# Polar factors of a complex linear-attention kernel: one reciprocal in place of two, the sign by bit operations, and more of the chain on ScalarE

## The chip, the cores and the metric

The kernel runs on one core of a Trainium2 chip. Time is device time in microseconds (us) of the whole program, and the median of several executions is compared. A profiled execution has a time of its own beside the span of its trace. The engines are PE (TensorE, matrix products), DVE (VectorE), ACT (ScalarE), POOL (GpSimd) and SP (SyncE, which issues most transfers). Each engine executes its own list of instructions strictly in order and waits for the others at semaphores, so an instruction that waits holds up all that stands behind it on its engine.

## The reference

Three stages follow one another: a gated linear recurrence with a complex decay per channel, a gated MLP behind an RMS norm, and an MLP with a maximum of three products. Cut to what matters:

```
mag = np.sqrt(a_re * a_re + a_im * a_im)
scale = np.minimum(mag, 0.999) / (mag + 1e-06)
a_re_n, a_im_n = (a_re * scale, a_im * scale)
for t in range(S):                         # S = 768 steps, 4 batches x 8 heads x 48 channels
    new_re = ar * S_re - ai * S_im
    new_im = ar * S_im + ai * S_re
    S_re, S_im = (new_re + kv, new_im)     # kv = outer product of k[t] and v[t]
    y[:, :, t] = np.einsum('bhd,bhde->bhe', q[:, :, t], S_re)

xn = x / np.sqrt(np.mean(x * x, axis=-1, keepdims=True) + 1e-06) * rms_g
x1 = (silu(xn @ w_gate) * (xn @ w_val)) @ w_out
h = np.maximum(np.maximum(x1 @ w1, x1 @ w2), x1 @ w3);  out = h @ w_out2
```

All data are fp32. The complex decay is used in polar form: its angle is summed over time, its magnitude min(mag, 0.999) * mag / (mag + 1e-6) is multiplied up over blocks of time.

## The kernel before, in words

The 3072 tokens are cut into 12 units of 256 tokens (two tiles of 128, `t` = 0 and 1). The program is software-pipelined by periods. Period `u` holds the attention of unit `u`, the polar factors of unit `u+1` (`polar` on every engine, and `polar_products`, which also runs on DVE), the first part of the gated MLP of unit `u-1` and the rest (`tail`) of the MLP of unit `u-2`. A last stage, `mlp2`, follows behind all periods. Polar factors are made in a prologue (unit 0) and in periods 0 to 10. Periods 3 to 10 are iterations of a loop; periods 0, 1, 2, 11 and later are written out. From period 2 to period 10 all parts are there at once: nine equal periods.

A period has 26 slots, 13 for each tile, and the order on every engine is fixed by them: for each slot the engine issues its MLP piece, its attention piece and then its polar piece (in the first slots of a tile ACT issues attention first). Nothing is scheduled by a planner; what stands in a slot is written in the code by slot numbers.

Attention of a tile: slots 0, 1, 2 (13, 14, 15) transpose Q, K and the doubled decays R on PE and copy them out of PSUM on ACT (line 433); the copy of one has to be done before PE makes the next, since all use the PSUM tile `pW`. Slot 3 makes a diagonal on ACT (line 444, eight small instructions). Slots 4 to 10 (17 to 23) are seven levels: 32 small matmuls on PE (line 796; 791 for the last), then one product of 96x1024 on DVE (line 642) that the next level on PE waits for, then a masked copy on DVE (line 647). POOL multiplies the decays up beside them (line 389). Slot 11 (24) makes the output, slot 12 (25) the state (lines 655 to 661).

MLP: PE makes gate and value for 12 blocks `f` in turn (18 matmuls of 128x256) and 9 more for the output; ACT takes Silu (`SG`, line 475), DVE multiplies (`HR`, line 699), ACT rounds (`h_hi`, line 479), DVE subtracts (`h_lo`, line 703), one step a slot. Slots 2 to 12 also hold the norm of the unit before (`normalise`) and `x_hi`, `x_lo` (lines 461, 693); the gate product of slot 13 waits for `x_lo`.

Polar of a unit, on tiles of 128x768 (`work` in the profile; AR, AI the parts of the decay, T1 to T3 scratch, R the decays, QL, KL the loaded q and k, QP, KP the rotated ones): the squares and their sum in slot 0, Sqrt on ACT in slot 3 (line 412, with a table load), four half-tile reciprocals on DVE in slots 4, 5, 8, 9 (line 537) with a Newton step for the magnitude (591, 593) in slots 6 and 10, three small steps in slot 11, a product of two denominators and its reciprocal, a tile at a time, in slots 12 to 14 (599, 547), the ratio for the half angle in 15 and 16 (602, 605), Arctan on ACT in 17, slope and sign and angle in 18 and 19, the decay in 20, the running angle on PE in 20 and 22 (lines 755, 756: two matmuls a tile), its whole turns taken off on DVE (563, 566), Sin, Sin of the half angle and its Square on ACT in 23, the cosine (572) and eight products with q and k (579, 628) on DVE in 24 and 25. `pol_v`, `pol_g` and `pol_a` count the finished steps of DVE's two lists and of ACT's.

PE's clock is granted at one of two levels, 1.2 or 2.4 GHz (0.5 and 1.00 in the profile's rows).

Of the kernel before, what the change touches and what calls it, by code (L numbers as in the profile page):

```python
# [63 lines left out]
def constants():  # L64
# [3 lines left out]
    for l in range(MASKED):  # L68
# [65 lines left out]
def attention_and_mlp1(nc, psum, shared, q, k, v, a_re, a_im, wg, wv, wo, rms_g, w1, w2, w3,  # L134
                       c_masks, c_eye, c_eye_band, c_tri, c_last, c_ones, c_keep, y_dram, x1_dram):
# [4 lines left out]
    with ExitStack() as mem:  # L140
# [135 lines left out]
        def _(sp):  # L276
# [43 lines left out]
            for dst, src in ((eye, c_eye), (eye_band, c_eye_band), (tri, c_tri), (last, c_last), (ones, c_ones)):  # L320
                sp.dma_start(dst[:], src).then_inc(const_in, 16)
# [12 lines left out]
            def batch(b, js):  # L334
                for j in js:
# [754 lines left out]
```

## Time and profile before

| | |
|---|---|
| median of 3 runs | 1460.63 us (1460.28 to 1464.58) |
| the profiled execution | 1460.01 us, span of its trace 1457.8 us |
| busy: PE, DVE, ACT, POOL | 1304.3, 997.7, 550.6, 148.5 us |
| mean granted PE clock | 0.963 |
| one of the nine equal periods | 88.7 us (the six windows below) |

The last sum of the polar work (line 569) starts at 1006.3 us of the span; what follows has none of it. Busy shares over the whole span mix these parts. So the rows below are from one period, period 6, and from the start of the program. The columns of the windows are, in this order, PE, PEld (PE's weight loads), DVE, ACT, POOL, the granted clock, and transfers.

### The profile page before, as it was taken

Reading aid. Unit: us, or ns where it says so; the run is one execution under the profiler, and the core shown is the slowest. Engines: PE = TensorE matmul, PEld = TensorE weight load, DVE = VectorE, ACT = ScalarE, POOL = GpSimd, SP = SyncE. Lnnn points to the kernel's source line nnn. Section 1 sums busy time; section 2 is a strip of 40 time slices with the busy share of each in tenths; the row PEclk is TensorE's granted clock in tenths of the full one; section 3 lists DMA queues with packets and bytes.
Section 4 is the critical chain, followed back from the end, with each engine's and each line's share of the span. In section 5 each row is a group of like instructions: output and inputs, shape, how many; then the busy total and the mean of one; then the engine's idle time right before and its main releaser. Section 6 shows DMA issues by size and latency. Waiting matters only on the chain. (4 is left out here: it accounts for less than half of the span.)

```text
span 1457.8 us, 33161 instructions
## 1 busy us (share of the span) xinstructions
PE 1304.3 (89%) x13192; PEld 1184.7 (81%) x13192; DVE 997.7 (68%) x1450; ACT 550.6 (38%) x1014; POOL 148.5 (10%) x211
## 2 busy tenths in 40 slices
PE   0879889998988889898989989889999999999999
PEld 0778778888878888888878878888999888888888
DVE  7697987979789697897969879697646242223222
ACT  2354244454344543444443344543425221222121
POOL 0174310101001010010100101010000000000000
PEclk9999999999999999999999999999999999999999
DMA  3703012120211203012030121201031200110100
GB/s 66 231 13 72 7 23 51 38 52 18 55 20 39 51 18 72 7 34 51 19 71 7 39 45 39 51 18 29 8 125 35 66 12 32 44 43 0 43 22 22
DMA packets 159735, 61.46 MB, mean 42 GB/s; under 512 B 128624, under 2 KB 157680, under 8 KB 159600
## 3 DMA queue, kind: packets, MB, share of 16 engines
q1 hardware_dynamic: 156144, 54.68, 15.1%
q10 hardware_dynamic: 3456, 4.72, 0.9%
q8 instruction: 117, 1.92, 0.6%
q14 instruction: 18, 0.15, 0.0%
HBM read 45.23 MB, written 14.16 MB: 41 GB/s over the span
## 5 line engine op out<-in xcount | busy, mean ns | idle before, releaser
L796 PEld LDWEIGHTS psum<-QK_T 96*64 96x64 f32 x4608 | 152.5, 143 | 103.3 <-DVE QK_T L642 63.8
L796 PE MATMUL psum<-QK_T 96*64 96x32 f32 x4608 | 168.5, 228 | 70.0 <-DVE QK_T L642 69.0
L1044 PE MATMUL psum<-wg_hi,w_hi 128*128 128x512 f32 x648 | 201.5, 393 | 3.2 <-DVE wg_hi L1009 3.2
L1044 PEld LDWEIGHTS psum<-wg_hi,w_hi 128*128 128x128 f32 x648 | 122.8, 190 | 28.8 <-DVE wg_hi L1009 3.4
L1015 DVE TENSOR_TENSOR max<-max,psum 128x512 f32<-128x512 f32 x36 | 24.7, 687 | 177.4 <-ACT max L978 177.4
L849 PE MATMUL psum<-x_hi,wv_hi 128*128 128x256 f32 x432 | 135.9, 315 | 0.0
L849 PE MATMUL psum<-x_hi,wg_hi 128*128 128x256 f32 x432 | 135.4, 313 | 0.3 <-DVE x_lo L693 0.2
L864 PE MATMUL psum<-h_hi,wo_hi 128*128 128x256 f32 x432 | 129.7, 300 | 1.6 <-DVE h_lo L703 1.4
L703 DVE TENSOR_TENSOR h_lo<-HR,h_hi 128x256 fp32r<-128x256 f32 x144 | 69.8, 485 | 84.3 <-ACT h_hi L479 84.3
L1044 PE MATMUL psum<-wg_hi,w_lo 128*128 128x512 f32 x324 | 127.1, 392 | 0.0
L849 PE MATMUL psum<-x_hi,wv_lo 128*128 128x256 f32 x432 | 126.7, 293 | 0.0
L849 PE MATMUL psum<-x_lo,wv_hi 128*128 128x256 f32 x432 | 126.2, 292 | 0.0
L864 PE MATMUL psum<-h_lo,wo_hi 128*128 128x256 f32 x432 | 125.9, 291 | 0.0
L864 PE MATMUL psum<-h_hi,wo_lo 128*128 128x256 f32 x432 | 125.3, 290 | 0.0
L475 ACT ACTIVATE SG<-psum 128x256 f32<-128x256 f32 x144 | 54.6, 379 | 187.2 <-PE psum L849 186.7
L849 PE MATMUL psum<-x_hi,wg_lo 128*128 128x256 f32 x432 | 124.5, 288 | 0.0
L849 PE MATMUL psum<-x_lo,wg_hi 128*128 128x256 f32 x432 | 124.2, 288 | 0.0
L479 ACT ACTIVATE h_hi<-HR 128x256 fp32r<-128x256 f32 x144 | 59.3, 412 | 157.5 <-DVE HR L699 157.5
L389 POOL TENSOR_TENSOR work<-RT 96x512 f32<-96x512 f32 x24 | 25.1, 1046 | 842.5 <-ACT RT L433 842.5
L775 PE MATMUL psum<-eye,work 128*96 128x128 f32 x576 | 77.1, 278 | 18.9 <-DVE work L628 18.2
L642 DVE TENSOR_TENSOR QK_T<-QK_T,work 96x1024 f32<-96x1024 f32 x72 | 89.5, 1244 | 4.1 <-PE psum L796 4.1
L642 DVE TENSOR_TENSOR QK_T<-QK_T,TOT 96x1024 f32<-96x1024 f32 x72 | 87.9, 1221 | 4.5 <-PE psum L796 2.7
(132 smaller groups left out, 3002.9 us busy)
## 6 DMA issues: line engine op xcount, KB each, us to landing
work<-in_a_re SPq DMA_DIRECT2D x24, 192.0 KB, 3.0
work<-in_a_im SPq DMA_DIRECT2D x24, 192.0 KB, 3.5
work<-in_q SPq DMA_DIRECT2D x24, 192.0 KB, 3.3
work<-in_k SPq DMA_DIRECT2D x24, 192.0 KB, 3.9
work<-in_v SPq DMA_DIRECT2D x24, 192.0 KB, 3.7
y_dram<-Y SPq DMA_DIRECT2D x48, 96.0 KB, 2.1
X<-y_dram SPq DMA_DIRECT2D x12, 384.0 KB, 4.0
x_dram<-X SPq DMA_DIRECT2D x12, 384.0 KB, 2.5
```

The source lines that it names most:

```text
L389: tt(TOT[l + 1].rearrange("p h n -> p (h n)"), tot[:, :, 0], tot[:, :, 1], ALU.mult).then_inc(totals, 1)
L475: nc.scalar.activation(SG[:, f % 2, :], pG[:, f % 2, 0:UT], ACT.Silu).then_inc(silu_done, 1)
L479: nc.scalar.activation(h_hi[:, f % 2, :], HR[:, f % 2, :], ACT.Copy).then_inc(hh_done, 1)
L642: tt(scaled_halves(l), scaled_halves(l), totals_of_other_half(l), ALU.mult).then_inc(scaled, 1)
L703: tt(h_lo[:, f % 2, :], HR[:, f % 2, :], h_hi[:, f % 2, :].bitcast(f32), ALU.subtract).then_inc(hl_done, 1)
L775: last_ = nc.tensor.transpose(pW[0:D2, h // 4, (h % 4) * P:(h % 4 + 1) * P], src, eye[:])
L796: m = mm(pL[cols, l % 2, h * HALF:(h + 1) * HALF].rearrange("p (n x) -> p n x", x=x), KT[:, h, cols], QT[:, h, cols].rearrange("p (n two x ...
L849: m = mm(pG[:, f % 2, o:o + UT], w[:, c, cols], x[:, c, :], start=(n == 0), stop=(n == 3 * KC - 1))
L864: m = mm(o, w[:, f, cols], x[:, f % 2, :], start=(f == 0 and n == 0 and c != 1), stop=(f == NF - 1 and n == 2), skip_group_check=True)
L1015: tt(M[:, j % 2, :], M[:, j % 2, :], pH[:, 3 * (j % 2) + 1, :], ALU.max).then_inc(max_done, 1)
L1044: m = mm(pH[:, 3 * (j % 2) + b, :], w, x[:, c, :], start=(n == 0), stop=(n == 3 * KC - 1))
```

## The change

Only the polar factors change. On DVE, the two chains of reciprocals (one of the magnitude, one of a product of two denominators) become one: with m the root from ACT's table, x = |a_re| + m, the reciprocal of (m + 1e-6) * x is taken once, in four half-tiles in slots 4, 6, 9 and 11, and multiplied by x for one denominator and by m + 1e-6 for the other. A Newton correction of m (`V_CORR`) is added to both, and the reciprocal of x is refined by `V_ERR` and `V_RDEN`. The sign of a_re goes into a_im by a bitwise AND and XOR (`V_SIGN`, int32 views), the half turn is kept as 0 or 0.5 (`V_FLIP`). ACT takes over the square of a_re (slot 0), |a_re| (slot 1), the square of m (slot 3), 1 - 1e-6 * (...) (slot 14), the addition that rounds the angle to whole turns (slots 20, 22), and the cosine as Sin of a right angle less the angle's magnitude. Sqrt moves from slot 3 to slot 2. The first products of q and k go from slot 20 to slot 16, the running angle is ready in slot 18. S1 and S2 are views of QP and KP of tile 0. `polar_products` is gone, and all its steps count on `pol_v`. A constant of 128x1 is loaded in addition.

On ACT (slots 2 to 4 of period 2), before: R's copy (433, 449 in the changed code), h_hi (479, 495), a square for the norm (467, 483), Silu (475, 491), diagonal (444, 460), Sqrt (412, 416), square of m (420).

```order
L433 ACTIVATE RT<-psum 96x1024
L479 ACTIVATE h_hi<-HR 128x256
L467 ACTIVATE X<-X 128x768
L475 ACTIVATE SG<-psum 128x256
L444 ACTIVATE work<-eye_band,DG 128x64 x8
L412 ACT_TABLE_LOAD
L412 ACTIVATE work<-work 128x768
L479 ACTIVATE h_hi<-HR 128x256
```

The same place in the changed kernel:

```order
L449 ACTIVATE RT<-psum 96x1024
L495 ACTIVATE h_hi<-HR 128x256
L483 ACTIVATE X<-X 128x768
L416 ACT_TABLE_LOAD
L416 ACTIVATE work<-work 128x768
L491 ACT_TABLE_LOAD
L491 ACTIVATE SG<-psum 128x256
L460 ACTIVATE work<-eye_band,DG 128x64 x8
L420 ACTIVATE work<-work 128x768
L495 ACTIVATE h_hi<-HR 128x256
```

Sqrt and with it both table loads now stand ahead of the Silu of slot 3, and the square of m behind the diagonal. Ahead of these rows a square (410) and a magnitude (413) are new in slots 0 and 1.

On DVE (slots 13 to 17 of period 2), before: the second reciprocal and the ratio, between them HR (699) and h_lo (703), up to the first level product (642).

```order
L599 TENSOR_TENSOR work<-work 128x384
L547 RECIPROCAL work<-work 128x384
L599 TENSOR_TENSOR work<-work 128x384
L547 RECIPROCAL work<-work 128x384
L699 TENSOR_TENSOR HR<-SG,psum 128x256
L602 TENSOR_TENSOR work<-work 128x768
L703 TENSOR_TENSOR h_lo<-HR,h_hi 128x256
L605 TENSOR_TENSOR work<-work 128x768
L699 TENSOR_TENSOR HR<-SG,psum 128x256
L642 TENSOR_TENSOR QK_T<-QK_T,RT 96x2x512
```

The same place in the changed kernel (HR is 684, h_lo 688, the level product 627):

```order
L575 SCALAR_TENSOR_TENSOR work<-work 128x768
L576 SCALAR_TENSOR_TENSOR work<-work 128x768
L579 TENSOR_TENSOR work<-work 128x768
L581 TENSOR_TENSOR work<-work 128x768
L684 TENSOR_TENSOR HR<-SG,psum 128x256
L584 SCALAR_TENSOR_TENSOR work<-work 128x768
L586 SCALAR_TENSOR_TENSOR work<-work 128x768
L688 TENSOR_TENSOR h_lo<-HR,h_hi 128x256
L589 TENSOR_TENSOR work<-work 128x768
L591 TENSOR_TENSOR X<-work 128x768
L684 TENSOR_TENSOR HR<-SG,psum 128x256
L627 TENSOR_TENSOR QK_T<-QK_T,RT 96x2x512
```

The reciprocals are gone from this place; between the first HR and the level product there are now four full-width steps where there were two.

The diff, cut to the lists of ACT and DVE (the removed lines of DVE stand above as `polar` and `polar_products`):

```diff
@@ scalar: polar
-                    wait(act, pol_g, G_ALL * u)
+                    wait(act, pol_v, V_ALL * u)
+                    nc.scalar.activation(T1[:], AR[:], ACT.Square).then_inc(pol_a, 1)
                     nc.scalar.activation(T2[:], AI[:], ACT.Square).then_inc(pol_a, 1)
-                if slot == 3:
+                if slot == 1:
+                    nc.scalar.activation(T3[:], AR[:], ACT.Abs).then_inc(pol_a, 1)
+                if slot == 2:
                     act.wait_ge(pol_v, V_ALL * u + V_POWER)
                     nc.scalar.activation(T2[:], T1[:], ACT.Sqrt).then_inc(pol_a, 1)
+                if slot == 3:
+                    act.wait_ge(pol_a, A_ALL * u + A_SQRT)
+                    wait(act, tr_ready, 8 * u - 6)
+                    nc.scalar.activation(S2[:], T2[:], ACT.Square).then_inc(pol_a, 1)
+                if slot == 14:
+                    act.wait_ge(pol_v, V_ALL * u + V_CORR)
+                    nc.scalar.activation(S2[:], S2[:], ACT.Copy, scale=-EPS, bias=1.0).then_inc(pol_a, 1)
                 if slot == 17:
-                    act.wait_ge(pol_g, G_ALL * u + G_RATIO)
-                    nc.scalar.activation(T3[:], T3[:], ACT.Arctan, scale=2.0).then_inc(pol_a, 1)
+                    act.wait_ge(pol_v, V_ALL * u + V_RATIO)
+                    nc.scalar.activation(T3[:], S1[:], ACT.Arctan).then_inc(pol_a, 1)
+                if slot in (20, 22):
+                    t = (slot - 20) // 2
+                    act.wait_ge(pol_v, V_ALL * u + V_DECAY)
+                    act.wait_ge(phase_sum, TPU * u + t + 1)
+                    nc.scalar.activation(T2[:, t, :], pW[:, t, 0:HD], ACT.Copy, bias=ROUND).then_inc(pol_a, 1)
                 if slot == 23:
                     act.wait_ge(pol_v, V_ALL * u + V_FRAC1)
-                    nc.scalar.activation(T2[:], FR[:], ACT.Sin, scale=2 * SIN_PI).then_inc(pol_a, 1)
-                    nc.scalar.activation(T1[:], FR[:], ACT.Sin, scale=SIN_PI).then_inc(pol_a, 1)
-                    act.wait_ge(pol_a, A_ALL * u + A_HALFSIN)
-                    nc.scalar.activation(T1[:], T1[:], ACT.Square).then_inc(pol_a, 1)
+                    nc.scalar.activation(T2[:], FR[:], ACT.Sin, scale=-2 * SIN_PI).then_inc(pol_a, 1)
+                    nc.scalar.activation(T1[:], FR[:], ACT.Abs).then_inc(pol_a, 1)
+                    act.wait_ge(pol_a, A_ALL * u + A_ABSFRAC)
+                    nc.scalar.activation(T1[:], T1[:], ACT.Sin, scale=-2 * SIN_PI, bias=right_angle[:]).then_inc(pol_a, 1)
@@ vector: polar (the whole list, without the waits on its own earlier steps)
+                if slot == 0:
+                    act_done(A_SQIM)
+                    stt(AI.bitcast(i32), AR.bitcast(i32), SIGN, AI.bitcast(i32), ALU.bitwise_and, ALU.bitwise_xor).then_inc(pol_v, 1)
+                if slot == 1:
                     stt(T1[:], T1[:], 2.0 ** -110, T2[:], ALU.max, ALU.add).then_inc(pol_v, 1)
+                if slot == 2:
+                    act_done(A_ABS)
+                    ts(AR[:], AR.bitcast(i32), 0, 0.5, ALU.is_lt, ALU.mult).then_inc(pol_v, 1)
+                if slot == 3:
+                    act_done(A_SQRT)
+                    tt(T3[:], T3[:], T2[:], ALU.add).then_inc(pol_v, 1)
+                    stt(S1[:], T2[:], EPS, T3[:], ALU.add, ALU.mult).then_inc(pol_v, 1)
+                if slot in (4, 6, 9, 11):
+                    nc.vector.reciprocal(S1[:, t, cols], S1[:, t, cols]).then_inc(pol_v, 1)
+                if slot == 11:
+                    act_done(A_SQROOT)
+                    tt(T1[:], T1[:], S2[:], ALU.subtract).then_inc(pol_v, 1)
+                if slot == 12:
+                    tt(S2[:], S1[:], T3[:], ALU.mult).then_inc(pol_v, 1)
+                if slot == 13:
+                    stt(T1[:], T1[:], 0.5, S2[:], ALU.mult, ALU.mult).then_inc(pol_v, 1)
+                    stt(S1[:], T2[:], EPS, S1[:], ALU.add, ALU.mult).then_inc(pol_v, 1)
+                if slot == 14:
+                    tt(T3[:], T3[:], T1[:], ALU.add).then_inc(pol_v, 1)
+                    tt(T2[:], T2[:], T1[:], ALU.add).then_inc(pol_v, 1)
+                if slot == 15:
+                    stt(T1[:], T3[:], -1.0, S1[:], ALU.mult, ALU.mult).then_inc(pol_v, 1)
+                    stt(S1[:], T1[:], 2.0, S1[:], ALU.add, ALU.mult).then_inc(pol_v, 1)
+                if slot == 16:
+                    tt(S1[:], S1[:], AI[:], ALU.mult).then_inc(pol_v, 1)
+                    tt(QK, QL.rearrange("p t x -> p (t x)"), KL.rearrange("p t x -> p (t x)"), ALU.mult).then_inc(pol_v, 1)
+                if slot == 18:
+                    act_done(A_ATAN)
+                    stt(T3[:], T3[:], 1.0 / PI, AR[:], ALU.mult, ALU.add).then_inc(pol_v, 1)
+                    stt(Rw, T2[:], float(np.float32(0.999)), S2[:], ALU.min, ALU.mult).then_inc(pol_v, 1)
+                if slot == 19:
+                    tt(QL[:], QL[:], Rw, ALU.mult).then_inc(pol_v, 1)
+                if slot in (20, 22):
+                    act_done((A_TURN0, A_TURN1)[t])
+                    stt(FR[:, t, :], T2[:, t, :], ROUND, pW[:, t, 0:HD], ALU.subtract, ALU.subtract).then_inc(pol_v, 1)
+                if slot == 21:
                     nc.vector.tensor_reduce(DG[:], QK.rearrange("p (n d) -> p n d", d=D), mybir.AxisListType.X, ALU.add).then_inc(pol_v, 1)
+                if slot in (24, 25):
+                    act_done(A_COS)
                     for dst, src in ((QP, QL), (KP, KL)):
                         tt(dst[:, t, :, 0:D], heads(src)[:, t], heads(T1)[:, t], ALU.mult).then_inc(pol_v, 1)
+                        tt(dst[:, t, :, D:D2], heads(src)[:, t], heads(T2)[:, t], ALU.mult).then_inc(pol_v, 1)
@@ sync: load_a waits for V_THETA (slot 18) instead of G_THETA (slot 19); tensor: the same for the running angle
```

## Rows read from the trace of the kernel before

**Rows 1.** The page's first part, all engines: busy us (share of the span) xinstructions.
```profile
PE 1304.3 (89%) x13192; PEld 1184.7 (81%) x13192; DVE 997.7 (68%) x1450; ACT 550.6 (38%) x1014; POOL 148.5 (10%) x211
```

**Rows 2.** Stretches of one period: from:to length, busy (x) by engine, clock.
```profile
574.36:586.49 12.13, 11.28 (x117) 10.89 (x115) 5.33 (x9) 10.99 (x22) 3.18 (x7) 1.00 0.60 128
586.49:607.83 21.34, 17.87 (x245) 16.23 (x245) 20.59 (x31) 6.31 (x10) 0.00 (x0) 0.89 0.01 2
607.83:617.69 9.86, 9.86 (x106) 9.16 (x107) 8.29 (x16) 3.30 (x6) 0.00 (x0) 0.89 0.09 22
617.69:627.91 10.22, 9.91 (x106) 9.47 (x104) 9.85 (x10) 7.87 (x18) 3.62 (x5) 1.00 0.12 40
627.91:650.50 22.59, 20.11 (x256) 17.65 (x257) 20.79 (x33) 5.35 (x10) 1.69 (x3) 0.92 0.18 36
650.50:663.10 12.60, 10.43 (x120) 9.66 (x119) 8.66 (x17) 4.68 (x8) 0.00 (x0) 1.00 0.10 21
```

**Rows 3.** Timeline of ACT, slots 0 to 4: start us, us, line, operation [idle before].
```profile
574.36 1.02 ACT L433 ACTIVATE QK_T<-psum 96x1024 f32<-96x1024 f32 x1 [5.00 <-PE psum L775]
...
579.42 1.02 ACT L433 ACTIVATE RT<-psum 96x1024 f32<-96x1024 f32 x1 [1.08 <-PE psum L775]
...
583.67 1.28 ACT L412 ACT_TABLE_LOAD   x1
...
585.72 0.40 ACT L479 ACTIVATE h_hi<-HR 128x256 fp32r<-128x256 f32 x1
```

**Rows 4.** Timeline of DVE, slot 4 of the same period.
```profile
586.15 0.43 DVE L703 TENSOR_TENSOR h_lo<-HR,h_hi 128x256 fp32r<-128x256 f32 x1 [2.93 <-ACT h_hi L479]
...
588.15 1.32 DVE L537 RECIPROCAL work<-work 128x192 f32<-128x192 f32 x1
```

**Rows 5.** Timeline of PE, slots 5, 10, 11, then 23 and 24.
```profile
587.76 1.13 PE L796 MATMUL psum<-QK_T 96*64 96x32 f32 x32 [2.12 <-DVE QK_T L642]
...
606.17 1.60 PE L791 MATMUL psum<-QK_T 96*64 96x64 f32 x16 [1.90 <-DVE QK_T L642]
...
610.99 0.83 PE L805 MATMUL psum<-eye,QK_T 96*128 96x96 f32 x8
...
649.00 1.15 PE L791 MATMUL psum<-QK_T 96*64 96x64 f32 x16
...
653.29 0.28 PE L864 MATMUL psum<-h_hi,wo_lo 128*128 128x256 f32 x1
653.41 0.82 PE L805 MATMUL psum<-eye,QK_T 96*128 96x96 f32 x8
```

**Rows 6.** Timeline of DVE, slots 12 to 17.
```profile
618.27 2.55 DVE L547 RECIPROCAL work<-work 128x384 f32<-128x384 f32 x1
...
624.12 0.42 DVE L699 TENSOR_TENSOR HR<-SG,psum 128x256 f32<-128x256 f32 x1 [0.30 <-ACT SG L475]
624.46 1.37 DVE L602 TENSOR_TENSOR work<-work 128x768 f32<-128x768 f32 x1
```

**Rows 7.** Two lines of DVE: duration ns min/median/max, first and last start, forms.
```profile
L537 DVE RECIPROCAL work<-work x48: 1295/1341/1354, 12.1 to 962.4; 128x192 f32<-128x192 f32 x48
...
L605 DVE TENSOR_TENSOR work<-work x12: 958/1149/2645, 29.2 to 981.1; 128x768 f32<-128x768 f32 x12
```

**Rows 8.** Timeline of PE (first row) and DVE, slots 17 to 22.
```profile
629.26 1.12 PE L796 MATMUL psum<-QK_T 96*64 96x32 f32 x32 [1.66 <-DVE QK_T L642]
...
638.51 1.22 DVE L642 TENSOR_TENSOR QK_T<-QK_T,work 96x1024 f32<-96x1024 f32 x1
...
649.10 0.56 DVE L563 TENSOR_SCALAR work<-psum 128x384 f32<-128x384 f32 x1 [1.53 <-PE psum L756]
```

**Rows 9.** Timeline of DVE in the prologue.
```profile
33.91 0.95 DVE L614 TENSOR_TENSOR work<-work 128x768 f32<-128x768 f32 x1
...
38.02 0.56 DVE L563 TENSOR_SCALAR work<-psum 128x384 f32<-128x384 f32 x1 [2.29 <-PE psum L756]
...
46.58 1.03 DVE L579 TENSOR_TENSOR work<-work 128x384 f32<-128x384 f32 x2
```

More of the change, by code:

```diff
@@ L77, in constants @@
         "c_tri": (s[:, None] <= s[None, :]).astype(np.float32),
-        "c_last": last,
+        "c_last": -last,
+        "c_right_angle": np.full((P, 1), PI / 2, np.float32),
         "c_ones": np.ones((P, P), np.float32),
@@ L162, in attention_and_mlp1 @@
         QP, KP = (row(n, 2).rearrange("p (t h d) -> p t h d", t=TPU, h=H) for n in (10, 12))
+        S1, S2 = (x[:, 0, :, :].rearrange("p h d -> p (h d)").rearrange("p (t x) -> p t x", t=TPU) for x in (QP, KP))
         KS = row(14).rearrange("p (h d) -> p h d", h=H)
@@ L319, in _ @@
             sp.dma_start(masks[:], c_masks).then_inc(const_in, 16)
-            for dst, src in ((eye, c_eye), (eye_band, c_eye_band), (tri, c_tri), (last, c_last), (ones, c_ones)):
+            for dst, src in ((eye, c_eye), (eye_band, c_eye_band), (tri, c_tri), (last, c_last), (right_angle, c_right_angle), (ones, c_ones)):
                 sp.dma_start(dst[:], src).then_inc(const_in, 16)
@@ L528, in done, with act_done @@
                     dve.wait_ge(pol_v, V_ALL * u + step)
+                def act_done(step):
+                    dve.wait_ge(pol_a, A_ALL * u + step)
                 if slot == 0:
[L530 to L531 removed]
+                    act_done(A_SQIM)
+                    stt(AI.bitcast(i32), AR.bitcast(i32), SIGN, AI.bitcast(i32), ALU.bitwise_and, ALU.bitwise_xor).then_inc(pol_v, 1)
+                if slot == 1:
@@ L532, in polar @@
                     stt(T1[:], T1[:], 2.0 ** -110, T2[:], ALU.max, ALU.add).then_inc(pol_v, 1)
-                if slot in (4, 5, 8, 9):
-                    t, half = divmod((4, 5, 8, 9).index(slot), 2)
+                if slot == 2:
[4 more added lines that the diff above has]
+                    tt(T3[:], T3[:], T2[:], ALU.add).then_inc(pol_v, 1)
+                    done(V_DEN0)
+                    wait(dve, tr_ready, 8 * u - 7)
+                    stt(S1[:], T2[:], EPS, T3[:], ALU.add, ALU.mult).then_inc(pol_v, 1)
@@ L535, in polar @@
+                if slot in (4, 6, 9, 11):
+                    t, half = divmod((4, 6, 9, 11).index(slot), 2)
                     cols = slice(half * HD // 2, (half + 1) * HD // 2)
-                    dve.wait_ge(pol_a, A_ALL * u + A_SQRT)
-                    nc.vector.reciprocal(T3[:, t, cols], T2[:, t, cols]).then_inc(pol_v, 1)
+                    done(V_PROD)
+                    nc.vector.reciprocal(S1[:, t, cols], S1[:, t, cols]).then_inc(pol_v, 1)
                 if slot == 11:
-                    dve.wait_ge(pol_g, G_ALL * u + G_MAG1)
@@ L723, in part @@
                     if do["polar"]:
-                        polar_in_order(u + 1, slot)
-            def polar_in_order(u, slot):
-                if slot == 0:
-                    polar_products(u, slot)
-                polar(u, slot)
-                if slot != 0:
-                    polar_products(u, slot)
+                        polar(u + 1, slot)
             nc.vector.memset(pL[:, 1, :], 0.0).then_inc(cleared, 1)
             dve.wait_ge(cleared, 4)
-            dve.wait_ge(const_in, 16 * 7)
+            dve.wait_ge(const_in, 16 * 8)
             for slot in range(SLOTS):
-                polar_in_order(0, slot)
+                polar(0, slot)
             periods(part, dve.Fori)
@@ L748, in polar @@
                     t = (slot - 20) // 2
-                    pe.wait_ge(pol_g, G_ALL * u + G_THETA)
+                    pe.wait_ge(pol_v, V_ALL * u + V_THETA)
                     if t == 0:
-                        wait(pe, pol_v, V_ALL * u)
                         wait(pe, tr_copied, 8 * u - 1)
```

126 lines of the change are left out of this document (27 added, 99 removed).

## The prediction

> **What bounds the kernel now.** I read the page's first part, then one period cut into six stretches, then the timelines of ACT, DVE and PE inside them, and last the start of the program. By the page PE is busy 1304.3 us, DVE 997.7 and ACT 550.6 [rows 1]: over the whole span ACT seems half empty. The stretches say otherwise, and the reader is to see three things in them [rows 2]. In slots 0 to 3 ACT is busy 10.99 of 12.13 us while DVE has 5.33: here ACT sets the end. In slots 4 to 9, 13 to 16 and 17 to 22 DVE is busy 20.59 of 21.34, 9.85 of 10.22 and 20.79 of 22.59. In slots 10 to 12 and 23 to 25 PE sets the pace; it is busy 9.86 of 9.86 in the former. Where DVE sets the pace, PE idles ahead of a level: 2.12 before slot 5 and 1.90 before slot 10 [rows 5], 1.66 before slot 18 [rows 8], each released by DVE's level product. So work taken from DVE pays only in the stretches that DVE ends, and work given to ACT costs in the first stretch.
>
> The sum is made for one of the nine equal periods (88.74 us by [rows 2]), times nine, with the start by itself. Periods from 11 on have no polar work and get nothing.
>
> **Slots 0 to 4: +2.9 us a period.** DVE waits 2.93 for ACT's h_hi, which ends at 586.12, and goes on with h_lo and the level product [rows 3, 4]. The table load and the Sqrt in front of h_hi take from 583.67 to 585.72, 2.05 together [rows 3], so a wide activation takes 2.05 - 1.28 = 0.77. The change puts four things ahead of this h_hi. The square of a_re comes between the copies of Q and K: K's copy is 0.77 later, and R's, which PE feeds, an estimated 0.6. The magnitude of a_re fits into the 1.08 that ACT idles before R's copy, and costs nothing. The second table load, which stood behind h_hi, now stands before Silu of slot 3: +1.28. The square of m stands behind the diagonal: +0.77. Together h_hi is 0.6 + 1.28 + 0.77 = 2.65 later. On DVE the late Silu is followed by HR, two steps of the norm and two dependent wide steps (DEN0 and PROD, some 0.97 each), which end about 0.25 after h_hi. The level product of slot 4 is then 2.9 late, and PE's wait of 2.12 grows to some 4.7. Bounds: 2.2 where R's copy isn't late at all and DVE's two steps end in time; 3.4 where the magnitude doesn't fit. I take 2.9, since each part but the 0.6 is a row's duration. In DVE's idle time of this stretch (12.13 less 5.33) hides the bitwise sign step: even at twice the 0.95 of a wide step [rows 9] it ends before anybody waits for it; without that cover it would cost its 0.95. Sin with a bias tensor, the comparison for the half turn and the fourth new activation (slot 14, between K's and R's copies) hide in idle time of their engines likewise, and the constant's transfer comes once, at the start.
>
> The table load's row is 1.28, and Sqrt starts 0.02 after it [rows 3]. The Trainium skill ("ScalarE: Activation LUTs", What ACT_TABLE_LOAD costs) gives 1283 ns for the load and about as much again for a drain, 2.66 us in all. The load's own time agrees, the drain is not to be seen in this row. By the page's total, this stretch would be 1.4 later, +12.4 us over nine periods, 1474 in all; I go by the row.
>
> **Slots 4 to 12: -2.65.** DVE loses in slots 4 to 9 one pair of Newton steps of half width (2 x 0.55, as the 0.56 of L563 [rows 8]) and one of four half-tile reciprocals (1.32 [rows 4], 1.34 in the median [rows 7]), which goes to slot 11: 2.4 less. Half of that is used: in slots 5 and 7 PE, with the mean's matmul and the clock at half for a part of the stretch (0.89 granted in the mean [rows 2]), would be next to be late, so -1.2. PE's wait before slot 10 then falls from 1.90 to 0.7. What followed on that wait is a piece at half clock: the 16 matmuls took 1.60 at 606.17 and 1.15 at 649.00, where no wait stood before them [rows 5]. From there to the output's transposes it is 4.82 (606.17 to 610.99), and 4.41 in the other tile (649.00 to 653.41), though with 9 more matmuls there, at 0.12 each (653.29 to 653.41): without the half clock 4.41 - 1.08 = 3.33, 1.45 less. The reciprocal and small steps now in slot 11 lie beside PE's stretch. Bounds: -1.2 if the clock stays at half, -3.2 if slots 5 and 7 let all but 0.65 through.
>
> **Slots 13 to 16: +1.8.** Two dependent reciprocals of 2.55 go [rows 6], and still this gets longer. HR of slot 15 at 624.12 already waits 0.30 for Silu [rows 6], which PE and R's copy set, not DVE. Up to there the five wide steps of the new chain (4.8) fit in place of 6.3, and the gain is idle time. Between that HR and the level product at 627.91 two wide steps stood in 3.79 us [rows 2, 6]; now there are four (ERR, RDEN, RATIO and the product of q and k, which came from slot 20). Two more at 0.95 [rows 9], without 0.1 of overlap, are +1.8, and PE's wait of 1.66 before slot 18 grows to some 3.4. Bounds: 1.6, where Silu comes a little earlier; 2.7, where both cost 1.37 as L602 does here [rows 6].
>
> Why 1.37: beside these steps POOL is busy 3.62 of the 10.22 [rows 2], and L605 takes 1149 ns in the median and 2645 at worst where its least is 958; the one-input reciprocal L537 stays within 1295 to 1354 [rows 7]. The Trainium skill ("SBUF — State Buffer", Who interferes with whom) says that a DVE instruction with two SBUF inputs contends with a POOL instruction that reads SBUF, one with a single input doesn't; the trace agrees. It speaks against the change, which puts two-input steps for one-input ones here; by it this stretch would go to its bound 2.7, +8 us over nine periods, 1469.
>
> **Slots 17 to 22: -1.0.** About 5 us of DVE's work go (the slope's and the sign's steps, the turns' rounding, the product moved out, a wide step in slot 17). Little of it is time: behind the longer wait PE runs at half clock in slots 17 and 18 (0.92 granted [rows 2]) and becomes the later one there, and in slots 20 and 22 DVE now waits for PE's running angle and then ACT's rounding, a hop of 0.5 to 0.6 each, where it waited 1.53 for PE alone in slot 22 [rows 8]. The level product at 638.51, 10.6 after that of slot 17 [rows 2, 8], would come at 9.7 and slot 23 at 21.6 for 22.59. Bounds: 0, and -2.5, half of the 5 us.
>
> **Slots 23 to 25: 0.** PE sets the time here; the cosine's step that leaves DVE (0.55) lies beside it.
>
> A period: 2.9 - 2.65 + 1.8 - 1.0 = +1.05; nine: +9.4.
>
> **The start: -8.6.** In the prologue nothing hides DVE. The angle is ready at 34.86 (L614 [rows 9]). Now: from the root, at 12.1 (where the first reciprocal begins [rows 7]), two wide steps 1.95, four reciprocals 5.15, nine wide steps 8.7, Arctan 0.84 and the angle 0.95: 29.7. The first product comes at 46.58 [rows 9]; less 5.1, and 0.5 more for the cosine's step, it is 41.0, or -5.6. Periods 0 and 1, without a full MLP on PE, should give 1.7 and 1.3 of DVE's saving of some 8 us a unit. Bounds: -4, if only the prologue gains and the loading of weights gives 1.6 back; -12, with twice as much in the two periods.
>
> The profiled execution took 1460.0; + 9.4 - 8.6 gives 1460.8. The median of the runs is 0.6 above it: 1461.4.
>
> **The rivals.** First, ACT's additions hide (faster). For it: ACT is busy 38% of the span [rows 1], and a wait of 2.93 [rows 4] can be nearly all late ordering that another order of waits takes up. Then the first term is 0, and a period is -2.65 + 1.8 - 1.0 = -1.85: 1460.6 - 16.7 - 8.6 = 1435. Against it: 10.99 of 12.13 busy, and the wait's own releaser is the engine that gets the work. If DVE's whole 8 us came back in each period, the end would be some 1380; PE, busy 79.5 of 88.74 in the period's stretches, forbids most of that.
>
> Second, PE's clock isn't given back (slower). Its wait before slot 5 doubles and that before slot 18 as well; PE may then run at 1.2 GHz as long as now or longer, in slots 10 and 11 too. Then the second term is its bound -1.2 and the fourth -0.5: 2.9 - 1.2 + 1.8 - 0.5 = +3.0 a period, +27; 1460.6 + 27 - 8.6 = 1479. It decides from the point where PE's wait before slot 10 stays over about 1.5. For it: the granted clock of 0.89 after the wait of 2.12. Against it: slots 13 to 16 and 23 to 25 are at 1.00 [rows 2] with PE fed.
>
> Third, the change doesn't do what it says: the bitwise step slow, or ACT's rounding waiting for more than PE. It would be seen in slot 0 or 20, cost up to 1 us a period there, and is within the other two cases' prices.
>
> **How the numbers follow.** What a measurement here can tell from no change is about 0.3%, 4.4 us. The forecast has 0.48: its own terms move by one or two us a period, so of that 0.25 lies within 0.3%, 0.10 faster, 0.13 slower. The hidden ACT work has 0.27, all faster. The clock has 0.25, all slower. So faster 0.37, same 0.25, slower 0.38. The lower bounds of all terms give 2.2 - 3.2 + 1.6 - 2.5 = -1.9 and 1431, the upper ones 3.4 - 1.2 + 2.7 = +4.9 and 1500. For 8 in 10 I take 1437 to 1484, which reaches into both rivals.
>
> **What would show it.** In the period of the changed kernel: the level product of slot 4 comes some 2.9 later after Q's copy, and PE idles about 4.7 before slot 5; PE's matmuls of slot 10 take 1.15, not 1.60; DVE idles 1.5 or more before HR of slot 15, and four wide steps follow it; slots 17 to 22 take about 21.6; DVE's busy time falls by some 90 us with hardly any change of the span; the prologue's first product starts near 41. A first stretch of the old length would make the forecast wrong on the fast side, half clock in slots 10 and 11 on the slow one.

## The result, and the profile after

The changed kernel takes 1490.04 us (median of 4 runs, 1483.59 to 1493.00) against 1460.80 for the kernel before; the ratio of the two is 1.0189, 95% interval 1.0147 to 1.0230. It is slower by 29 us, outside the forecast range of 1437 to 1484. The profiled execution took 1493.0, its span is 1491.1 (before: 1457.8), and the mean granted clock fell from 0.963 to 0.937. The page's first part, as in [rows 1]:

```profile
PE 1332.8 (89%) x13192; PEld 1210.6 (81%) x13192; DVE 916.0 (61%) x1342; ACT 598.0 (40%) x1086; POOL 151.8 (10%) x211
```

DVE lost 82 us of work, where some 90 were foreseen, and ACT took on 47. PE is busy 28.5 us longer with the same 13192 matmuls: they ran slower. The six windows of a period whose length is near the mean (period 7; columns as in [rows 2]):

```profile
680.83:696.38 15.55, 12.38 (x117) 11.96 (x116) 7.97 (x13) 14.61 (x26) 3.25 (x7) 0.92 0.46 98
696.38:717.48 21.10, 18.97 (x249) 17.36 (x250) 18.57 (x28) 5.01 (x8) 0.00 (x0) 0.84 0.01 2
717.48:725.87 8.39, 8.39 (x104) 7.68 (x103) 7.08 (x13) 3.30 (x6) 0.00 (x0) 1.00 0.10 25
725.87:737.93 12.06, 10.12 (x105) 9.47 (x103) 10.11 (x14) 10.15 (x20) 5.34 (x7) 1.00 0.10 34
737.93:760.13 22.20, 20.90 (x256) 18.42 (x257) 16.03 (x25) 4.67 (x10) 0.09 (x1) 0.85 0.19 37
760.13:772.39 12.26, 10.49 (x121) 9.72 (x120) 7.24 (x15) 4.78 (x9) 0.00 (x0) 1.00 0.09 21
```

The first stretch is 3.4 longer than in [rows 2], the fourth 1.8. In the second and the fifth DVE now has 2.5 and 6.2 us of idle time, and they are hardly shorter: the clock there is 0.84 and 0.85. ACT (its first row and the eight from the table load on) and then DVE in the first stretch, to be held beside [rows 3, 4]:

```profile
680.83 1.02 ACT L449 ACTIVATE QK_T<-psum 96x1024 f32<-96x1024 f32 x1 [5.64 <-PE psum L749]
...
689.08 1.28 ACT L416 ACT_TABLE_LOAD   x1
690.37 0.84 ACT L416 ACTIVATE work<-work 128x768 f32<-128x768 f32 x1
691.23 1.28 ACT L491 ACT_TABLE_LOAD   x1
692.53 0.38 ACT L491 ACTIVATE SG<-psum 128x256 f32<-128x256 f32 x1
692.81 2.01 ACT L460 ACTIVATE work<-eye_band,DG 128x64 f32<-128x64 f32 x8
694.72 0.83 ACT L420 ACTIVATE work<-work 128x768 f32<-128x768 f32 x1
695.45 0.41 ACT L495 ACTIVATE h_hi<-HR 128x256 fp32r<-128x256 f32 x1
```

```profile
695.16 0.96 DVE L561 SCALAR_TENSOR_TENSOR work<-work 128x768 f32<-128x768 f32 x1
696.04 0.42 DVE L688 TENSOR_TENSOR h_lo<-HR,h_hi 128x256 fp32r<-128x256 f32 x1
696.38 1.22 DVE L627 TENSOR_TENSOR QK_T<-QK_T,RT 96x1024 f32<-96x1024 f32 x1
```

From Q's copy to h_hi it is 14.62, where [rows 3] have 11.36. About 0.5 of this is half clock in the first 2.4 us of the stretch (0.92 in the mean); in periods 2 to 5 and 8, which have little or none of it there, h_hi comes at 14.1 to 14.2. ACT is busy for all but 0.94 of the stretch, and h_lo follows DVE's PROD (L561) without a gap. PE's waits of the same period, ahead of slots 0, 5, 10 and 18 (as in [rows 5, 8]), and a window of 6.5 us behind the second:

```profile
679.29 1.50 PE L749 MATMUL psum<-eye,work 128*96 128x128 f32 x8 [2.10 <-DVE work L613]
...
697.65 1.92 PE L770 MATMUL psum<-QK_T 96*64 96x32 f32 x32 [4.43 <-DVE QK_T L627]
...
715.82 1.14 PE L765 MATMUL psum<-QK_T 96*64 96x64 f32 x16 [0.70 <-DVE QK_T L627]
...
739.19 1.92 PE L770 MATMUL psum<-QK_T 96*64 96x32 f32 x32 [2.71 <-DVE QK_T L627]
```

```profile
697.50:704.00 6.50, 6.35 (x66) 5.64 (x68) 4.65 (x8) 1.92 (x3) 0.00 (x0) 0.52 0.01 3
```

The wait before slot 5 went from 2.12 to 4.43, that before slot 18 from 1.66 to 2.71, and the one before slot 10 from 1.90 to 0.70. All of PE's idle time in a period grew by 1.3 us (9.2 to 10.5 on the mean of periods 2 to 9); the other 1.8 of the 3.04 by which a period is longer is PE's busy time. Where the longer waits stand PE runs at 1.2 GHz for about 6.8 us afterwards in most periods, where it was mostly 3.4 in the kernel before. By the trace, half clock takes 14.3 us of a period on the mean, 9.0 before. While PE is slow DVE waits for it; these are DVE's waits between the level products of slots 5 and 6, 2.36 in all, where period 6 of the kernel before has 0.54:

```profile
703.32 0.42 DVE L656 TENSOR_SCALAR X<-psum 128x256 f32<-128x256 f32 x1 [1.85 <-PE psum L811]
...
704.59 1.22 DVE L627 TENSOR_TENSOR QK_T<-QK_T,work 96x1024 f32<-96x1024 f32 x1 [0.51 <-PE psum L770]
```

The six stretches of all kernels of this study follow, as means over periods 2 to 9, from the starts of Q's copies and of the level products of slots 4, 10, 17 and 23; "half" is the time at 1.2 GHz in a period, added up from windows of 0.5 us. Each row is from one profiled execution; that of "before, filled" took 13 us more than its kernel's median, the others lie within 5 us of theirs. The kernels' names are explained in the next section.

| kernel | 0-3 | 4-9 | 10-12 | 13-16 | 17-22 | 23-25 | period | half |
|---|---|---|---|---|---|---|---|---|
| before | 12.27 | 21.48 | 9.29 | 10.17 | 22.75 | 12.27 | 88.23 | 9.0 |
| changed | 15.27 | 21.18 | 8.39 | 12.04 | 21.89 | 12.50 | 91.27 | 14.3 |
| Sqrt later | 12.92 | 20.74 | 8.39 | 12.03 | 21.33 | 12.83 | 88.24 | 9.6 |
| one step | 15.15 | 21.22 | 8.39 | 9.95 | 20.92 | 12.73 | 88.35 | 9.7 |
| PE filled | 15.28 | 19.10 | 8.38 | 12.04 | 20.40 | 12.44 | 87.63 | 2.1 |
| square alone | 15.34 | 21.33 | 8.39 | 12.04 | 22.11 | 12.46 | 91.67 | 15.9 |
| both orders | 12.77 | 20.80 | 8.39 | 9.94 | 21.21 | 12.26 | 85.36 | 5.9 |
| both, filled | 12.86 | 20.38 | 8.38 | 9.95 | 20.86 | 12.44 | 84.87 | 0.7 |
| before, Sqrt early | 13.55 | 22.57 | 9.12 | 10.17 | 22.75 | 12.19 | 90.34 | 11.5 |
| before, filled | 12.92 | 20.74 | 9.61 | 10.17 | 23.21 | 12.50 | 89.15 | 5.6 |

### The profile page after: what moved, and what is told of

Read it like the earlier page. It is cut to its first block and busy times, and to the rows that moved or that the text cites. A ratio compares the mean times of both kernels' runs of the same rounds, so it can differ in the third digit from the quotient of the medians.

```text
span 1491.1 us, 32947 instructions
## 1 busy us (share of the span) xinstructions
PE 1332.8 (89%) x13192; PEld 1210.6 (81%) x13192; DVE 916.0 (61%) x1342; ACT 598.0 (40%) x1086; POOL 151.8 (10%) x211
## 5 line engine op out<-in xcount | busy, mean ns | idle before, releaser
L770 PEld LDWEIGHTS psum<-QK_T 96*64 96x64 f32 x4608 | 164.3, 152 | 115.7 <-DVE QK_T L627 87.5
L770 PE MATMUL psum<-QK_T 96*64 96x32 f32 x4608 | 180.7, 235 | 82.5 <-DVE QK_T L627 81.9
L684 DVE TENSOR_TENSOR HR<-SG,psum 128x256 f32<-128x256 f32 x144 | 58.8, 408 | 82.0 <-ACT SG L491 81.6
```

The source lines that it names most:

```text
L684: tt(HR[:, f % 2, :], SG[:, f % 2, :], pG[:, f % 2, UT:2 * UT], ALU.mult).then_inc(h_raw, 1)
L770: m = mm(pL[cols, l % 2, h * HALF:(h + 1) * HALF].rearrange("p (n x) -> p n x", x=x), KT[:, h, cols], QT[:, h, cols].rearrange("p (n two x ...
```

## The experiments

**Sqrt later.** The changed kernel with ACT's order of slots 2 to 4 undone:

```diff
 ACT
-                if slot == 2:    # Sqrt
+                if slot == 3:
-                if slot == 3:    # square of m
+                if slot == 4:
 DVE
-                if slot == 3:    # DEN0, PROD
+                if slot == 4:
-                if slot in (4, 6, 9, 11):    # reciprocals
+                if slot in (5, 6, 9, 11):
```

> The changed kernel with Sqrt back in slot 3 behind the diagonal, the square of m in slot 4 behind h_hi, and DVE's two steps on them (DEN0, PROD) in slot 4 behind the level product (first reciprocal in slot 5). Theory 'ACT's order in slots 0 to 4, and through PE's longer wait the clock': h_hi of slot 4 comes 1.28 + 0.75 = 2 us earlier, the stretch from Q's copy to the level product falls from 15.3 to about 13.2, PE's wait before slot 5 from 4.4 to about 2.4, and the half clock behind it from 6.5 to 3.4 us; a period 2 to 3 us shorter, 1463 to 1472 in all against 1490. Rival 'the four new ACT steps cost by their mere busy time, wherever they stand': the same work is done, no more than 0.5 us a period, 1486 to 1490. Rival 'the clock falls by itself, whatever the waits are': the stretch is 2 us shorter but half clock lasts as long as now (18 to 20 us a period), 1472 to 1478.

It took 1461.94 (12 runs; ratio to the kernel before 1.0008, 0.9994 to 1.0023), 28 us less than the changed kernel. The windows of slots 0 to 3 and 4 to 9 in its period 7:

```profile
659.58:672.54 12.96, 12.09 (x117) 11.67 (x116) 6.13 (x11) 12.58 (x24) 3.53 (x7) 0.93 0.53 112
672.54:693.31 20.77, 18.02 (x249) 16.32 (x250) 20.26 (x30) 7.04 (x11) 0.00 (x0) 0.92 0.01 2
```

PE's waits before slots 5 and 18 of the same period:

```profile
673.81 1.12 PE L770 MATMUL psum<-QK_T 96*64 96x32 f32 x32 [2.14 <-DVE QK_T L627]
...
715.01 1.19 PE L770 MATMUL psum<-QK_T 96*64 96x32 f32 x32 [2.71 <-DVE QK_T L627]
```

The first stretch is 2.3 shorter on the mean, PE's wait before slot 5 is 2.14, and half clock behind it lasts 3.4 us. The median is 1 us under the theory's range. ACT executes the same instructions, so their mere busy time was not the cost. And half clock fell with the wait: the mean of 14.3 us a period fell to 9.6, so the clock doesn't fall by itself (the 18 to 20 of the expectation was too high for the mean of the changed kernel). But the wait before slot 18 is as long as in the changed kernel, 2.71, and half clock behind it lasts 3.4 us in each of periods 2 to 9, where it was 5.5 on the mean: the length of the wait just ahead is not all that sets it, and what else does stays open.

**Square alone.** Only the square of m moves to slot 4; Sqrt, DEN0 and PROD stay.

> The changed kernel with the square of m alone moved from slot 3 to slot 4 behind h_hi; Sqrt, DEN0 and PROD stay. Theory 'ACT's table load and DVE's two steps both end late': h_hi ends 0.75 earlier, but DVE's PROD ends as late as before (at present 0.1 to 0.2 after h_hi), so the level product of slot 4 comes 0 to 0.2 earlier: stretch from Q's copy 15.1 to 15.3, 1485 to 1490. Rival 'ACT alone sets it': 0.75 a period in this stretch (14.5), 1478 to 1483.

1493.08 (4 runs; 1.0207, 1.0178 to 1.0236): nothing gained, 3 us over the theory's range and 10 over the rival's. Its ACT row of h_hi, and DVE's rows behind it:

```profile
606.34 0.40 ACT L495 ACTIVATE h_hi<-HR 128x256 fp32r<-128x256 f32 x1
```

```profile
606.79 0.96 DVE L561 SCALAR_TENSOR_TENSOR work<-work 128x768 f32<-128x768 f32 x1
607.66 0.42 DVE L688 TENSOR_TENSOR h_lo<-HR,h_hi 128x256 fp32r<-128x256 f32 x1
```

h_hi is done at 606.74, and h_lo starts at 607.66 behind PROD. The late Silu ties ACT and DVE together, and both have to be moved, as the run above did.

**One step.** ERR and RDEN go to slot 14, where DVE waits for Silu, RATIO to slot 15, the product of q and k to slot 17 behind the level product:

```diff
-                if slot == 15:
                     done(V_MAG)      # ERR, RDEN: now the end of slot 14
...
-                if slot == 16:
+                if slot == 15:
                     done(V_RDEN)     # RATIO
...
+                if slot == 17:
                     dve.wait_ge(qk_in, 64 * u + 64)     # product of q and k
```

> The changed kernel with ERR and RDEN in slot 14, where DVE waits for Silu, RATIO in 15 and the product of q and k in slot 17 behind the level product: one wide step in place of four between the HR of slot 15 and the level product of slot 17. Theory 'late steps between HR and the level product': the stretch from tile 1's Q copy to that level product falls from 12.04 to about 9.8, PE's wait before slot 18 from 2.7 to about 1, the half clock behind it shortens or goes; in period 0, where these steps take up to 2.65 each, 3 to 5 us; 2.2 to 3 us a period, 1460 to 1470 in all. Rival 'the stretch is set by Silu and PE': less than 0.7 us a period, 1483 to 1490.

1457.49 (12 runs; 0.9970, 0.9953 to 0.9986), 32.5 less than the changed kernel: the theory's way, and 2.5 us under its range. Slots 13 to 16 and 17 to 22 of its period 6:

```profile
619.70:629.65 9.95, 9.82 (x105) 9.39 (x103) 9.19 (x12) 8.38 (x19) 3.36 (x5) 1.00 0.12 41
629.65:650.50 20.85, 18.58 (x256) 16.14 (x257) 16.73 (x26) 6.33 (x12) 2.59 (x2) 1.00 0.20 39
```

PE's waits before slots 18 and 20:

```profile
630.92 1.13 PE L770 MATMUL psum<-QK_T 96*64 96x32 f32 x32 [1.40 <-DVE QK_T L627]
...
637.65 1.12 PE L770 MATMUL psum<-QK_T 96*64 96x32 f32 x32 [0.96 <-DVE QK_T L627]
```

Two microseconds go in the stretch itself, and 1.0 more behind it: PE's wait before slot 18 is now 1.40 (the 1.0 of the forecast stands before slot 20), and the clock stays at 1.00.

**PE filled.** The changed kernel with products that nobody reads behind PE's pieces of slots 4 and 17:

```diff
+                    if do["attention"] and do["tail"] and slot in (4, 17):
+                        pe.wait_ge(tr_copied, 4 * (TPU * u + slot // 13) + 3)
+                        for _ in range(14 if slot == 4 else 8):
+                            mm(pW[:, 1, 0:P], ones[:], tri[:], start=True, stop=True)
```

> The changed kernel with 14 additional products of 128x128 on PE behind its piece of slot 4 and 8 behind that of slot 17 (from period 2 on), 3.7 and 2.1 us at full clock, written where nobody reads: PE's waits of 4.4 and 2.7 before slots 5 and 18 are filled with work that nobody needs. Theory 'PE's longer waits lengthen the half clock': half clock behind both places goes (13 us a period less at 1.2 GHz), slots 4 to 10 take 19 to 20 in place of 21.2, slots 17 to 23 20.5 to 21.3 in place of 21.9; 2 to 3.5 us a period, 1458 to 1472 in all, though PE does more. Rival 'PE's waits cost only themselves': the same or slower, 1490 to 1500.

1461.53 (12 runs; 0.9992, 0.9975 to 1.0009): 28.5 us less than the changed kernel, though PE does more and no wait of ACT or DVE was touched. Slots 4 to 9 and 17 to 22 of its period 5:

```profile
501.61:520.19 18.58, 16.38 (x249) 15.04 (x250) 18.32 (x28) 5.01 (x8) 0.00 (x0) 1.00 0.01 2
...
540.65:561.05 20.40, 18.91 (x260) 16.29 (x259) 15.95 (x25) 4.67 (x10) 0.10 (x1) 1.00 0.21 40
```

The additional products of slot 4, and PE's wait behind them:

```profile
498.27 3.29 PE L871 MATMUL psum<-tri,ones 128*128 128x128 f32 x28
502.88 1.12 PE L770 MATMUL psum<-QK_T 96*64 96x32 f32 x32 [1.32 <-DVE QK_T L627]
```

They leave 1.32 of the wait of 4.43 (each product shows as two matmuls), and half clock goes from 14.3 to 2.1 us a period. At full clock slots 4 to 9 take 18.6 in place of 21.1, and DVE is busy 18.32 of it: here DVE's lighter load is the time. The whole loss against the kernel before can thus be undone at either end, by ACT's order or by PE's clock.

**Before, filled.** The same products, 7 and 5, in the kernel before.

> The kernel before with additional products of 128x128 on PE, 7 behind its piece of slot 4 and 5 behind that of slot 17 (1.9 and 1.3 us, from period 2 on), where it waits 2.1 and 1.7. Theory 'half clock is a cost of its own': of the 9.0 us a period at half clock 5 to 7 go; slots 4 to 10 are then set by DVE (busy 20.6 of 21.3) and gain under 0.7, slots 10 to 13 keep theirs, slots 17 to 23 gain up to 0.5: 0 to 1.2 us a period, 1450 to 1460: little, since here DVE and not the clock sets the pace. Rival 'the clock alone makes the difference between the two kernels': as much as in the changed kernel, 3 us a period, 1432 or less.

1463.07 (13 runs; 1.0015, 1.0000 to 1.0031): no gain, over the 1450 to 1460 of the theory and far from the rival's 1432. The profiled execution took 1475.9, the longest of them. Slots 4 to 9 and 17 to 22 of its period 5:

```profile
508.82:529.45 20.63, 17.27 (x256) 15.61 (x255) 20.42 (x32) 6.31 (x10) 0.00 (x0) 1.00 0.01 2
...
548.04:571.88 23.84, 21.07 (x264) 18.27 (x263) 20.79 (x33) 5.35 (x10) 1.69 (x3) 0.93 0.18 34
```

At full clock the first stretch falls by 0.7 only, since DVE is busy 20.42 of 20.63. The second grows by 1.2, still with 3.4 us of half clock; in periods 3, 7 and 8, where it has none, it takes 22.6 as before. In these two stretches the half clock of the kernel before thus lay mostly in DVE's shadow. It did not in slots 10 to 12, where PE sets the pace: they take 8.4 at full clock and 9.7 to 9.9 with 1.6 to 3.3 us of half clock (kernel before, periods 2 to 9). The execution with additional products also takes about 1 us more in slots 0 to 3 of periods 4 to 9 than the kernel before in most of its periods (13.1 for 12.1), in four of them with a gap of 0.75 on PE in slot 0 for which the trace shows no releaser; so the missing gain in the whole is not explained by DVE alone.

**Before, Sqrt early.** One line of the kernel before (`if slot == 3` becomes `if slot == 2` at ACT's Sqrt); no instruction is added.

> The kernel before with nothing but Sqrt moved on ACT from slot 3 to slot 2, so that both table loads stand ahead of Silu of slot 3 as in the changed kernel; no instruction is added. Theory 'the place of the table loads costs, not the amount of work': h_hi of slot 4 comes 1.28 later, the stretch from Q's copy to the level product grows from 12.3 to about 13.6 and PE's wait before slot 5 from 2.1 to 3.4; 1.3 us a period and up to 1.2 more where half clock lasts longer, ten periods: 1473 to 1485 against 1460. Rival 'ACT's idle time takes it up': under 0.4 us a period, 1460 to 1464.

1484.57 (5 runs; 1.0166, 1.0142 to 1.0191): 24 us for the place of two table loads. The windows of slots 0 to 12 of its periods 7 and 9, and PE's wait in the former:

```profile
675.55:689.10 13.55, 11.27 (x117) 10.88 (x115) 5.26 (x10) 12.30 (x23) 3.05 (x7) 1.00 0.55 115
689.10:710.86 21.76, 17.99 (x249) 16.55 (x250) 20.60 (x32) 5.01 (x8) 0.00 (x0) 0.92 0.01 2
710.86:719.26 8.40, 8.40 (x104) 7.70 (x103) 8.23 (x16) 3.31 (x6) 0.00 (x0) 1.00 0.11 25
...
856.94:870.50 13.56, 11.28 (x117) 10.89 (x115) 5.25 (x10) 12.30 (x23) 3.06 (x7) 1.00 0.53 114
870.50:893.23 22.73, 19.35 (x245) 17.68 (x246) 20.68 (x31) 5.00 (x8) 0.00 (x0) 0.83 0.01 1
893.23:903.12 9.89, 9.89 (x106) 9.19 (x107) 8.33 (x16) 3.30 (x6) 0.00 (x0) 0.88 0.09 22
```

```profile
690.37 1.57 PE L796 MATMUL psum<-QK_T 96*64 96x32 f32 x32 [3.55 <-DVE QK_T L642]
```

The first stretch grew by the 1.28 of one load. The wait before slot 5 is 3.55 in both periods; behind it half clock lasts 3.4 us in the one and 6.8 in the other, which has a further 3.4 in slots 10 and 11 and is 2.5 longer for it. In this kernel and in the changed one the same code is thus long or short by what the clock does: behind a wait of 3.54 period 8 has 10.2 us of half clock and takes 92.5.

**Weights elsewhere.** In periods 0 and 1 ACT and POOL split the weights into a rounded part and a rest. In this run of the changed kernel slots 13 to 17 of period 0 are left out of that, the blocks go to the other slots (`if period == 0 and PREP <= slot <= PREP + 4: return []`).

> The changed kernel, in which no weights are split in slots 13 to 17 of period 0 (ACT's rounding and POOL's subtraction of these blocks go to the other slots of periods 0 and 1). Theory 'POOL's subtractions stretch DVE's two-input steps there': ERR, RDEN, RATIO and the product of q and k of period 0 take about 0.95 each in place of 1.64, 2.64, 2.64 and 1.75, the stretch from tile 1's Q copy to the level product of slot 17 falls from 12.9 to 8.5 to 10, PE's wait of 5.3 before slot 18 by as much; with the clock behind it 3 to 6 us at the start and nothing in later periods, 1484 to 1487 against 1490. Rival 'the steps are long for another reason, or the split collides with other steps as much': less than 1.5 us at the start.

In the changed kernel DVE's RDEN and RATIO of period 0 are these:

```profile
88.33 2.64 DVE L586 SCALAR_TENSOR_TENSOR work<-work 128x768 f32<-128x768 f32 x1
91.00 2.64 DVE L589 TENSOR_TENSOR work<-work 128x768 f32<-128x768 f32 x1
```

With the split elsewhere, they and the level product of slot 18:

```profile
85.01 0.96 DVE L588 SCALAR_TENSOR_TENSOR work<-work 128x768 f32<-128x768 f32 x1
86.00 0.96 DVE L591 TENSOR_TENSOR work<-work 128x768 f32<-128x768 f32 x1
...
91.45 4.67 DVE L629 TENSOR_TENSOR QK_T<-QK_T,work 96x1024 f32<-96x1024 f32 x1 [0.58 <-PE psum L772]
```

The stretch fell from 12.9 to 8.2, so the steps were long because of what the split puts on POOL beside them; its subtractions now meet the level product. The median is 1485.07 (4 runs, 1480.25 to 1499.27; 1.0199, 1.0159 to 1.0240), 5 less than the changed kernel's with runs that overlap: what the edit is worth in the whole is not settled.

**Both orders, without and with filling.** The two reorderings together; the same with 7 and 3 products on PE; and that with the weights elsewhere.

> Both reorderings of the two kernels before, no additional products. Theory (the two orders are independent, each with its clock): the savings add, 4 to 6 us a period, 1435 to 1455, under the kernel before (1460.8). Rival 'another bound comes at once (PE at half clock, the hop over ACT in slots 20 and 22)': they add up to half, 1455 to 1470.

> Both reorderings and the additional products on PE (7 behind slot 4, 3 behind slot 17), the weights' split as in the changed kernel. Theory 'once ACT's order is right, DVE's chain of levels sets slots 4 to 10 and full clock gives little': as in the run with all four edits 0.4 us a period less than without the products, 1422 to 1427 against 1428. Rival 'full clock in these slots gives what it gave the changed kernel': 2 us a period, 1405 to 1412.

> Both reorderings (Sqrt later; one wide step in place of four), the weights' split kept out of slots 13 to 17 of period 0, and 7 and 3 additional products behind slots 4 and 17, where PE waits 2.15 and 1.0. Theory: half clock behind slot 5 (3 to 5 us a period of the 5.9 there are) goes, slots 4 to 10 fall from 20.8 to about 19.5, the start gains 2 to 4: 1410 to 1420 against 1428 without these two. Rival 'DVE is the bound again in slots 4 to 10': 1422 to 1428.

They took 1428.16 (5 runs; 0.9769, 0.9744 to 0.9793), 1428.25 (5 runs; 0.9771, 0.9750 to 0.9793) and 1433.09 (5 runs; 0.9808, 0.9790 to 0.9826). The orders add up: 28 and 32.5 make 60.6, and both together gave 61.9, 7 us better than the 1435 to 1455 of the theory. This beats both kernels, by 2.3% the one before. With filling, 1428.25 is 1 us over the expected 1422 to 1427. Slots 4 to 9 without filling (periods 3 and 7), and with filling:

```profile
313.33:334.99 21.66, 19.40 (x249) 17.73 (x250) 20.24 (x30) 7.03 (x11) 0.00 (x0) 0.84 0.01 2
...
656.35:676.73 20.38, 17.91 (x249) 16.25 (x250) 20.07 (x30) 7.03 (x11) 0.00 (x0) 0.92 0.01 2
```

```profile
572.29:592.68 20.39, 17.20 (x256) 15.55 (x255) 20.09 (x31) 7.04 (x11) 0.00 (x0) 1.00 0.01 2
```

A half clock of 3.4 us (0.92) costs nothing in period 7, as DVE is busy 20.1 of 20.4, and 0.2 to 0.3 in periods 2, 8 and 9; one of 6.8 (0.84) costs 1.3. Filling therefore gains 0.5 a period. In the profiled executions it is lost at the start: period 2 begins at 217.9 without, at 222.2 with filling, though the code up to there is the same. The third kernel missed its expectation of 1410 to 1420: its period is no shorter (84.96), its period 2 begins at 221.4, and why its median is 5 above the other two is not settled.

## Why the prediction was wrong

By its own steps, in the profiled executions:

- **Slots 0 to 4, +2.9:** measured +3.0. The order on ACT, the later K copy, both table loads and the square were priced right (h_hi 2.8 later for 2.65 where the stretch has no half clock), and that DVE's PROD ends as late as h_hi too (the run with the square alone). PE's wait was to be 4.7 and is 4.4. The Trainium skill's 2.66 for a table load ("ScalarE: Activation LUTs", What ACT_TABLE_LOAD costs) is not seen: the next instruction starts 1.29 after the load's start at 689.08.
- **Slots 4 to 12, -2.65:** measured -0.3 and -0.9, -1.2. This step failed. The mechanism of its second half held: PE's wait before slot 10 fell to 0.7, and slots 10 to 12 run at full clock. But its 1.45 (by its own figures 4.82 less 3.33 are 1.49) was read from period 6 and taken nine times, while only periods 4 to 8 of the kernel before have half clock there, behind a wait of 1.9 that all nine have; the mean gain was 0.9. Its first half priced DVE's relief with the half clock left as it was in [rows 2], while the term ahead of it doubled the wait that stands ahead of that half clock. Half clock in slots 4 to 9 went from 3.7 to 6.8 us on the mean, PE became the later one between the level products of slots 5 and 6, and of the 2.0 us by which DVE's work fell (20.59 to 18.57) 1.8 went into idle time. With PE kept busy the stretch gains 2.4.
- **Slots 13 to 16, +1.8:** measured +1.87. HR waits 1.88 for Silu, four wide steps follow (1.37, 1.25, 1.04 and 0.99), and three of them can go elsewhere. The bound of 2.7, by which contention with POOL would set this stretch, was not reached.
- **Slots 17 to 22, -1.0:** measured -0.86, with the waits for ACT's rounding as foreseen; at full clock it would be -1.8 to -2.4 (runs with one step, and filled).
- **Slots 23 to 25, 0:** measured +0.2.
- **The start, -8.6:** measured +3.2 at the begin of period 2 (224.1 to 227.3), and this step failed too. The prologue gave its share: the first product comes at 41.64 for the forecast 41.0, the first copy of Q 5.5 earlier. Periods 0 and 1 were to give 1.7 and 1.3 and cost 4.4 and 4.3: only DVE's saving had been booked for them, though ACT's order and the four steps stand in them as in all others, and the split of the weights on POOL nearly triples two of those steps in period 0. With both orders the two periods take 173.7 and 177.9 us in two executions of the same code, for 182.6 in the changed kernel and 173.9 before. The size holds to some 6 us only: in the run "before, filled", whose code up to period 2 is that of the kernel before, period 2 begins at 229.9.

The sum of periods 2 to 10 is 8 x 3.04 + 4.0 = 28.3 for 9.4, the start 3.2 for -8.6, and behind period 10 another 1.7 whose cause stays open: 33 us, the difference of the spans.

Of the rivals, the second (the clock) had the mechanism, partly in the wrong place: it has half clock stay in slots 10 and 11, where it went, and prices its growth at nothing behind slot 5 and at 0.5 us a period behind slot 18. That its +3.0 a period is the measured 3.04 is therefore luck in part: slots 4 to 9 gained 0.3 where it has 1.2, and slots 10 to 12 gained 0.9 where it has nothing. Its 1479 is 11 short, mostly the start. Half clock in slots 10 and 11, which the prediction named as the sign of being wrong on the slow side, did not appear, and the kernel was slow all the same. The first, that ACT's additions hide, fell for the order as written; in another order nearly all of them do hide (12.77 in slots 0 to 3 for 12.27), and 1428 is even under its 1435. That the bitwise step is slow fell: it takes 0.96.

## What to carry to other kernels

Where PE is, or becomes, the later engine, price a longer wait of PE twice: by its length, and by the matmuls that run at 1.2 GHz behind it. Where DVE sets the pace, the slow matmuls cost little (the kernel before, slots 4 to 9). Look at the clock in more than one period, since the same code has it differently from one to the next. And where one term of a sum lengthens a wait, price the next stretch again with the clock that follows. When work moves to an engine with a low busy share, its place in that engine's list counts: what stood ahead of an instruction that DVE's chain of levels waits for was paid in full (1.28 us for one table load), the same work behind it nearly free (slots 0 to 3 take 12.8 to 12.9 in place of 12.3). A loss of 29 us was here a gain of 32 by moving nine steps, with not one instruction less.

## What the hardware showed

- Half clock followed PE's waits unevenly: in one execution of the kernel before with Sqrt early it lasted 3.4 us behind a wait of 3.55 in one period, 6.8 behind the same wait in another, and 10.2 behind 3.54 in a third. The four runs of the changed kernel lie 9.4 us apart (1483.59 to 1493.00); the 29 of the kernel before that were taken with the first experiments lie just as far apart (1456.97 to 1466.35).
- DVE's step with two inputs in SBUF took 2.64 beside POOL's work on the weights and decays in period 0, and 0.96 with the weights' split kept away. The Trainium skill ("SBUF — State Buffer", Who interferes with whom) names just this pair as one that contends, and these rows agree.
- The steps whose price the trace of before did not show cost about what their neighbours do: 0.96 for the bitwise step, 0.93 for Sin with a bias tensor (0.85 for the Sin without one).
